# Values products of attention gathered in two steps of nine instead of five, and the FFN units around them dealt anew

## The edit

All five values products of half 0 stand in the first values step, and all five of half 1 stand two steps later. The copies of a half out of PSUM follow two steps behind its products. The units of the FFN are dealt over the nine steps in other numbers, with the same sum of 32: the steps with values products get none. The parts of the weight product are dealt in the same way. Two step distances are changed so that GpSimd's split of x and its store keep their steps.

```diff
 LAG_PV = LEAD + 16
 N_PV = 2 * (MAIN + 1)
-LAG_X = [LAG_PV + MAIN // 2 + 1, LAG_PV + MAIN + 1]
+PV_STEPS = [LAG_PV, LAG_PV + 2]
+LAG_X = [at + 2 for at in PV_STEPS]

-SHARE = [3, 2, 2, 5, 4, 6, 5, 3, 2]
+SHARE = [0, 3, 5, 5, 6, 5, 6, 0, 2]

-PRODUCT_SHARE = [2, 2, 2, 3, 2, 3, 2] + [1] * 5 + [3, 2, 3, 2] + [1] * 5 + [3, 2, 3, 2] + [1] * 5 + [3, 2, 3, 2] + [1] * 3
+PRODUCT_SHARE = [2, 2, 2, 3, 2, 3, 2] + ([0, 1, 0, 2, 2] + [3, 2, 3, 2]) * 3 + [0, 1, 0, 2]

@@ SyncE
-                for behind in (1, 6):
+                for behind in (1, 7):
                     n = pair_at(s, LAG_X[1] + behind)
@@ TensorE
                 for k in range(N_PV):
-                    if pair_at(s, LAG_PV + k // 2) is not None:
-                        values_of(pair_at(s, LAG_PV + k // 2), k)
+                    if pair_at(s, PV_STEPS[k // (MAIN + 1)]) is not None:
+                        values_of(pair_at(s, PV_STEPS[k // (MAIN + 1)]), k)
@@ GpSimd
-                n = pair_at(s, LAG_X[1] + 5)
+                n = pair_at(s, LAG_X[1] + 6)
```

## The computation

```python
scores = scale * (q @ k.T)                     # 32 heads, 576 x 576
thresh = scores.max(-1) - tau
scores = where(scores >= thresh, scores, -1e9)
attn = exp(scores - max); attn /= attn.sum(-1) + 1e-9
x = attn @ v                                   # as 2304 x 512
h = x @ w_in                                   # 512 x 2048
x = (relu(h) + alpha * min(h, 0)) @ w_out      # 2048 x 512
a, b = x @ w1, x @ w2                          # 512 x 1024
out = ((a * b) @ w3) @ w_out2                  # 1024 x 1024, 1024 x 512
```

## Where the time went without the edit

| | before |
|---|---|
| median of three runs | 1012.07 us (1011.14 to 1012.1) |
| span of the profiled execution | 1009.2 us |
| TensorE busy | 957.2 us (95%) |
| VectorE busy | 656.8 us (65%) |
| ScalarE busy | 420.9 us (42%) |
| GpSimd busy | 522.0 us (52%) |
| values products (line 739) busy on TensorE | 107.2 us in 640 records |
| scores (line 720) busy on TensorE | 119.4 us in 640 records |

### One profiled run, no edit

How to read it: one execution, slowest core, us unless ns; L and a number is a source line. 1 busy time by engine, 2 the same in 40 slices (tenths; PEclk the granted TensorE clock), 3 DMA queues, 4 the chain that set the end, 5 groups by cost and what they waited for, 6 DMA issues and landing times.

```text
span 1009.2 us, 18283 instructions
## 1 busy us (share of the span) xinstructions
PE 957.2 (95%) x6656; PEld 873.1 (87%) x6656; DVE 656.8 (65%) x1624; ACT 420.9 (42%) x982; POOL 522.0 (52%) x610
## 2 busy tenths in 40 slices
PE   3699877999999999999999999999999999999998
PEld 2577554888888888889999999999999999999998
DVE  6899888999999999922343232423855647647544
ACT  5677655857676767434323232322311213112110
POOL 4978768867676767333434333333732524426322
PEclk9999997999999999999999999999999999999999
DMA  7299899786878785768163222222140200200001
GB/s 273 69 269 285 245 303 264 189 261 189 256 198 250 195 253 140 218 171 296 58 228 118 94 95 94 95 94 95 59 180 1 95 1 7 89 1 25 25 1 47
DMA packets 57017, 146.95 MB, mean 146 GB/s; under 512 B 8544, under 2 KB 24928, under 8 KB 54880
## 3 DMA queue, kind: packets, MB, share of 16 engines
q1 hardware_dynamic: 45936, 113.35, 35.2%
q10 hardware_dynamic: 10992, 32.45, 11.5%
HBM read 74.33 MB, written 27.79 MB: 101 GB/s over the span
## 4 chain that ended last, share of the span: by engine, by line
PE 75%; DVE 9%; DMA 5%; POOL 4%; SPq 3%; issue 3%; ACT 1%; ACTq 0%; POOLq 0%
PE psum L872 18%; PE psum L777 13%; PE psum L831 12%; PE psum L816 11%; PE psum L884 10%; PE psum L739 6%; PE psum L720 5%; SPq L559 3%; DVE nmx L1144 2%; DVE e_ring L1157 2%; DMA zbuf<-ybuf 2%; DMA raw_a<-weights 2%; DMA k_raw<-k 1%; POOL w_a L1364 1%; POOL e_ring L1393 1%
## 5 line engine op out<-in xcount | busy, mean ns | idle before, releaser
L1364 POOL TENSOR_TENSOR g<-g_raw,g 128x288 fp32r<-128x288 f32 x160 | 132.5, 839 | 213.4 <-ACT g L1019 196.5
L720 PE MATMUL psum<-ks,qs 128*128 128x288 f32 x640 | 119.4, 316 | 34.7 <-DVE e_ring L1157 22.0
L1393 POOL TENSOR_SCALAR e_ring<-e_ring,rden,uni 128x576 f32<-128x576 f32 x144 | 118.6, 824 | 52.1 <-DVE rden L1168 46.1
L720 PEld LDWEIGHTS psum<-ks,qs 128*128 128x128 f32 x640 | 101.6, 204 | 47.3 <-DVE e_ring L1157 27.6
L973 ACT ACTIVATE e_ring<-psum,nmx 128x576 f32<-128x576 f32 x144 | 106.7, 741 | 59.0 <-DVE nmx L1144 58.6
L1189 DVE SCALAR_TENSOR_TENSOR g_raw<-g_raw,beta_sb,psum 128x288 f32<-128x288 f32 x128 | 65.0, 511 | 96.0 <-ACT g_raw L1015 95.4
L1015 ACT ACTIVATE g_raw<-psum 128x288 f32<-128x288 f32 x128 | 52.6, 411 | 171.3 <-PE psum L816 156.9
L1157 DVE SCALAR_TENSOR_TENSOR e_ring<-psum,thr,e_ring 128x576 f32<-128x576 f32 x144 | 115.2, 800 | 12.3 <-ACT e_ring L973 11.7
L1144 DVE TENSOR_REDUCE nmx<-psum 128x1 f32<-128x576 f32 x144 | 108.5, 754 | 17.6 <-PE psum L720 16.3
L739 PE MATMUL psum<-zbuf,vs 128*64 128x320 f32 (+1 forms) x640 | 107.2, 431 | 6.8 <-DMA zbuf<-ybuf 6.7
L1176 DVE STREAM_TRANSPOSE ybuf<-e_ring 128x576 f32<-128x576 f32 x144 | 110.6, 768 | 2.3 <-POOL e_ring L1393 2.3
(11 more groups left out here) (89 smaller groups left out, 1415.2 us busy)
## 6 DMA issues: line engine op xcount, KB each, us to landing
zbuf<-ybuf SPq DMA_DIRECT2D x96, 180.0 KB, 3.9
zbuf<-ybuf SPq DMA_DIRECT2D x96, 144.0 KB, 4.0
xy<-xs SPq DMA_DIRECT2D x12, 1152.0 KB, 5.4
raw_a<-weights SPq DMA_DIRECT2D x49, 256.0 KB, 7.0
q_raw<-q ACTq DMA_DIRECT2D x16, 576.0 KB, 6.1
xs<-x_hl SPq DMA_DIRECT2D x32, 288.0 KB, 5.1
k_raw<-k ACTq DMA_DIRECT2D x15, 576.0 KB, 7.5
zbuf<-ybuf ACTq DMA_DIRECT2D x32, 180.0 KB, 4.7
```

The source lines that it names most:

```text
L720: last = mm(dst, qs[:, par, at:at + P], ks[:, par, part, h, cols], start=(m == 0), stop=(m == 2 * len(terms) - 1))
L1364: sub = lambda out_, a, hi: nc.gpsimd.tensor_tensor(out_, a, hi.bitcast(F32), ALU.subtract)
L1393: nc.gpsimd.tensor_scalar(e, e, rden[:, i:i + 1], uni[:, i:i + 1], ALU.mult, ALU.add)\
```

## Measured

Slower: a run takes 3.2% more time than it did.

The changed kernel takes 1042.78 us (median; 1039.54 to 1050.17), the one before 1011.61 us in the same session: 1.0325 times the time, 95% interval 1.0293 to 1.0357, 31 us slower. The profiled execution of the changed kernel was its longest (1050.17 us, span 1048.3), so the profile shows the loss somewhat large: 1048.3 against 1009.2 us, 39.1 us. Of these, 38.5 us have arisen by the time when the FFN work behind attention begins (501.90 against 463.42 us).

What follows compares the result with a forecast made beforehand. TensorE was taken to bound the kernel, VectorE close behind. Ten pairs at 0.6 us give 6 us, perhaps one more, less 2 us for unevenness: 4 to 5 us gained, so 1007.5 us, range 1002 to 1014 us.

Steps and rivals of the forecast that it cites:

- TensorE sets the pace and VectorE follows closely: Attention beside fill work, 250 to 350 us: TensorE busy 99.13 of 100 us, VectorE 94.01; before that neither full.
- Three turns fewer a pair save 0.6 us: TensorE leaves values products for other work two times a pair, not five, saving 0.6 of a pair's 25 us.
- The turns save time where TensorE is full, and 4 to 5 us are left: Ten pairs with TensorE full give 6 us, earlier pairs perhaps one more; 2 us taken back for uneven steps.
- The bound of 24.3 us a pair: With VectorE at 94% busy, a pair of attention can't shrink much below 24.3 us.
- Heavy steps starve VectorE: Steps with five values products cost VectorE 0.3 us each, 0.6 us a pair, again in fill: 1015 us; slower 0.22.

## Afterwards

### Why the prediction was wrong

The main cause: in the changed kernel the store of x of one pair (two DMAs of 288 KB, for some pairs three) is issued between the block moves of half 0 and of half 1 of the next pair, because one distance in the DMA queue's list was left as it was while the step it counts from moved up by one. With this store alone put back behind the moves, the changed kernel takes 1015.58 us instead of 1042.78; with this store alone moved forward in the kernel before, that one takes 1039.4 us instead of 1010.17. Against the kernel before in the same session, the first leaves 5.4 of 31.2 us, the second brings 29.2 us.

- **TensorE sets the pace and VectorE follows closely.** The prediction weighed only these two. The block moves that the values products wait for have no term in its sum: a later arrival was put at nothing, without a reason. This is the step that failed. Two distances were changed along with the step from which they count, one for GpSimd's split of x and one for the store of that x. They hold their place for the pairs whose x GpSimd splits; for the others (the first four and every odd one) the distance was left at 1, and the store went one step forward. Nine of the changed kernel's ten waits ahead of half 1 lie on exactly the successors of these: 3.84, 4.45, 5.16, 5.74, 2.26, 4.14, 2.51, 3.57 and 0.68 us. The tenth, 3.86 us in the very first pair, has no store ahead of it and belongs to the last point. Writing out the DMA queue's list for two pairs, before and after, would have shown it.
- **What a stall costs.** TensorE's idle time for blocks rose by 36.2 - 6.7 = 29.5 us. It was paid twice over in part: behind eight of the ten stalls the same twenty records of values products that take 2.91 us take 4.28 to 5.60 us, 16.3 us more in all. Behind the first of them the granted clock is 0.50 (rows in the last section). Against it stands what the grouping saved. Over the whole profiled execution, 39.1 us longer, TensorE is idle 34.1 us more and busy 5.0 us more (962.2 against 957.2).
- **Three turns fewer a pair save 0.6 us.** The turn was there, and the size too small on TensorE itself. Five products in one group take 2.84 us, not the 3.05 us that were reckoned from 1.22 us for two, and the scores behind them 0.74 us where 0.52 us is usual, so a turn into scores costs 0.22 us, as much as one into FFN products. Per pair: five groups of 1.22 + 0.19 are 7.1 us, two of 2.84 + 0.22 are 6.1 us, so 0.9 us saved. In a kernel with half 1 three steps behind half 0 instead of two, and the store behind the moves, the values products are busy 94.4 us instead of 107.2, 12.8 us less, or 0.8 us a pair; some 2 us of it are groups that ran slowly in the kernel before and at their usual length in this one, so 0.65 us a pair is an estimate for the grouping alone.
- **The turns save time where TensorE is full, and 4 to 5 us are left.** This step isn't borne out either. That kernel, which has groups of five too, is 3.0 us faster than the kernel before (1007.2 against 1010.17), but not by this way. Where TensorE was full it gains nothing: from 240 to 440 us TensorE does 1375 matmuls, where the kernel before did 1383, in 193.45 us of work instead of 198.58, and waits for the rest. Its lead of 3.1 us arises before 240 us, and shrinks behind it. Before 240 us the waits for blocks also fell, from 6.7 to 0.6 us; how much of the lead is theirs and how much the grouping's was not separated. That 3.0 lies near 4 to 5 is luck. (The bound of 24.3 us a pair doesn't follow from the rows either: 0.94 of 25 us is 23.5 us. It is no term of the sum.)
- **Heavy steps starve VectorE.** This was the strongest way seen to the slower side, with 1015 us. It isn't the cause of the loss: the same kernel, with half 1 three steps behind, has two such heavy steps a pair too, and is faster than the kernel before. But the starving itself is there. From 200 to 430 us VectorE waits 15.0 us for scores in that kernel, where it waited 8.6 us, some 0.7 us more a pair, and from 250 to 350 us it is busy 91.76 us, where it had 94.01. This fits the missing gain in the stretch where TensorE was full; no run shows it alone to be the reason.
- **Half 1 is needed too soon.** This wasn't foreseen, and is the second, smaller part. Half 1 begins in the same step as before, but less work stands ahead of it, so TensorE reaches it before its blocks are there even with the store out of the way: 14.1 us of waits, against 6.7 before. In the very first pair the blocks are there at about 63.2 us in both; TensorE is ready for them at 61.3 us instead of 63.1, and waits 1.88 us instead of 0.23. One step more between the halves takes the waits to 0.6 us and the time from 1015.58 to 1007.2 us. A single wait is known to about 2 us only: the changed kernel, the one with the store put back and the one with two DMAs of 1 KB in the store's place have the same lists up to this first wait, and show 3.86, 1.88 and 2.48 us.

The chain of the changed kernel shows the turn and the heavy step (start, us, what):

```profile
322.98 2.09 PE psum L778 x14
325.07 0.52 PE psum L721 x4
325.59 2.84 PE psum L740 x18
328.43 0.74 PE psum L721 x4
...
329.19 0.76 DVE nmx L1145
```

The waits of the FFN products' weight loads for "issue", 19.3 us in 41 waits from 200 to 430 us before, are 1.4 us in one after; those of the scores' loads are new. The turn has moved to the scores, fewer times:

```profile
PEld psum L721 <- issue: 8.8, 16, 1.0
...
PEld psum L778 <- issue: 1.4, 1, 1.4
```

The Trainium skill, "TensorEngine Tiling (Array Packing)", Key Properties, says that a change of tiling mode drains TensorE. The rows agree: values products (128 x 64 tiles) stand next to scores and FFN products (128 x 128 tiles), and each way out of them costs 0.19 to 0.22 us. The precision changes at the same places (plain fp32 against split numbers), so the rows don't tell how much of it is the tiling.

### What to carry to other kernels

When a step of a schedule moves, write out every engine's in-order list around it, the DMA queues' above all, and look for entries that count from that step: a store that slips ahead of more urgent moves can cost several times what the change was to bring (here 26 to 29 us, where 4 to 5 us were forecast as gain). Issue what a matmul waits for ahead of bulk stores that nobody waits for yet, and judge such a slip by the load it puts on the DMA engines too, and not by its time in the queue alone. If all products of a group come at once, their inputs are needed at the first one, so gathering work needs an earlier transfer or a later group. And work taken off a full engine need not shorten the kernel: here TensorE did 5 us less work from 240 to 440 us and got no further.

### What the runs showed of the hardware

Issuing a DMA takes no fixed time. In the changed kernel six block moves (three of 180 KB, three of 144 KB) were issued in 4.39 us behind a stretch in which the DMA engines had been busy only 0.07 of the time, and six of the same sizes in 6.73 us right behind two stores of 288 KB, with single ones up to 1.90 us; the first six landed 3.0 to 3.2 us after their issue (medians), the second six 6.1 to 6.6 us. Only a small part of this difference is the stores': in the kernel before, where nothing stands between, the second six moves of the same pair took 6.01 us to issue. Two DMAs of 1 KB in the place of the stores held the queue 1.27 us and left the kernel's time as it was (1015.21 against 1015.58 us); half 1's blocks were there 17.7 us after the pair's first move, 17.6 us with nothing between and 20.1 us with the stores (means of seven pairs). The Trainium skill, "DMA: Bandwidth & Descriptors", Queues, rings and completion order, says that on each DMA engine the descriptors of one issuing queue are consumed in ring order; that stores of 288 KB ahead of the moves cost 26 us over the kernel, and two DMAs of 1 KB nothing, agrees with it.

A stall of TensorE can be followed by a slow stretch. In the changed kernel, around the first stall (61.1 to 65.0 us), the rows are (stretch and its length; busy time of TensorE, its weight loads, VectorE, ScalarE, GpSimd; granted clock; DMA share; GB/s):

```profile
60.00:65.00 5.00, 1.14 (x9) 0.77 (x7) 5.00 (x17) 3.40 (x8) 1.89 (x3) 0.89 1.03 273
65.00:70.60 5.60, 5.60 (x21) 3.36 (x21) 0.93 (x4) 0.92 (x3) 4.81 (x5) 0.50 0.91 360
```

After 3.86 us of waiting, the whole group of half 1 ran at 0.50 of 2.4 GHz, the lower level of 1.2 GHz, and took 5.60 us where 2.91 us is usual. So a wait of 3.9 us cost TensorE 6.5 us. Waits of up to 2.93 us in the kernel with the store put back were followed by groups of 2.91 us, and one of 3.21 us by a group of 4.60 us; but in the kernel with two DMAs of 1 KB in the store's place groups of 4.60 us stand behind waits of 1.68 to 2.48 us, and in the changed kernel a group of 2.91 us behind one of 2.26 us, so the length of the last wait alone doesn't decide it.
